# Scaling local-attention probabilities on GpSimd, and key projections ahead of query projections

## The chip, the cores and the metric

The kernel runs on one core of one Trainium2 chip. The metric is the device time of one execution in microseconds (us), lower is better. Engines are named TensorE (PE), VectorE (DVE), ScalarE (ACT), GpSimd (POOL) and SyncE (SP, which here only issues DMAs). Each has its own instruction queue and works through it in order; a `wait_ge` on a semaphore holds up everything behind it on that engine.

## The reference

Three blocks one after another, for a batch of 2 sequences of 768 tokens and 512 channels, all in float32:

```python
def reference(q, k, v, moe, moe2):
    # 1. local attention, 8 heads of 64: window |i-j| < 16, and 24 block summaries
    k_sum = k.reshape(B, H, nb, 32, D).max(axis=3)
    v_sum = v.reshape(B, H, nb, 32, D).mean(axis=3)
    a = softmax([mask(scale * q @ k.T), scale * q @ k_sum.T + log(32)])
    x = a @ [v, v_sum]                         # -> (B, 768, 512)
    # 2. mixture of 4 attention experts (head size 64), causal, top 2 of 4
    w = softmax over the 2 largest of x @ w_gate
    out = sum_e w[e] * (softmax(causal(scale * (x @ wq[e]) @ (x @ wk[e]).T)) @ (x @ wv[e]) @ wo[e])
    # 3. token mixing and channel mixing
    u = out + (relu(out.T @ w_tok1) @ w_tok2).T
    return u + relu(u @ w_ch1) @ w_ch2
```

## The kernel before

Matrix products that need full precision are done as three fp32r products: each operand is split into a high part (a rounding copy) and a low part (the value less its high part), and high x high, high x low and low x high are summed. ACT mostly makes high parts from PSUM ("hi"), DVE the low parts ("lo"). The weights are split by POOL, in 8 chunks: wv with the gate, wq, wk, wo, two of tok1, two of tok2. They go through a staging buffer `raw` with two halves, so SP loads chunk n only when chunk n-2 has been split (`c_lo`).

The work of one sequence (`sequence(b, more)`, written once for each engine) is an order written out by hand:

1. **Local attention**, 12 units u of 128 queries by 4 heads (u // 6 is the head group q, u % 6 the tile t). Unit u: PE scores (`a_scores`), DVE maximum (`a_maxima`, L1086), ACT four exponentials that also give the sums (`a_exps`, L862), DVE sum + 1e-9 and reciprocal (L1091, L1094) and the scaling of the 128x480 probabilities (L1096, signals `a_norm`), PE transposes (`a_transpose`, L558), copies to SBUF by DVE (L1104) and ACT (L895), PE values (`a_values`), and hi (L901) and lo (L1111) of the result. The step k of the loop takes scores and maximum of unit k, the scaling of unit k-1, the transposes of unit k-2 and the values of unit k-3. Block maxima of the keys (`key_maxima`, L1223, with the fill L1231), scaled key windows (`key_windows` on ACT, L875) and block sums of the values (`value_sums`, L1237) for head group 1 are made at k = 3 to 6. The pairs of heads 0 and 1 of the next sequence get theirs at the end of the expert loop of the sequence before. The block means go from PE through ACT into `VW` and by DMA (`place_means`) further.
2. **Expert projections.** `m_value` gives values and gate logits of each of the six 128-token tiles, `m_project(b, g)`, g = 0 to 7, queries or keys of one half of the tokens (384) and one pair of experts: twelve 128x384 products. Its number says what it is: `n, key, pair = g // 4, (g // 2) % 2, g % 2`. Evicting queries takes two instructions on ACT (L912) and two on DVE (L1125), keys four and four. `gate` is a chain of small DVE instructions with one exponential on ACT in the middle.
3. **Expert loop**, 16 units (`UNITS`; unit 0 is tile 0 with all 4 experts, unit 1 tile 1, units 2 and 3 tile 2 with two experts each, and so on). Scores, DVE maximum (L1177), ACT exponentials (L929), transposes (L662), copies (L1188), values, weights (`m_weights`), output projection. The scores of unit 0 wait for projections 0 to 3, those of unit 4 (the first of tile 3) for all eight; the scores of unit u also wait for the exponentials of unit u-2. PE issues the scores of units 0 and 1 between the last projections.
4. **Token mixing**, during which the scores of the next sequence's first units are already made. After both sequences, four groups of channel mixing, nearly all PE.

In the first sequence POOL paces its first three splits by `a_norm`:

```python
PACED = ((3, 4, 5), (6, 7, 8), (9, 10, 11))
```

chunk n's high part after unit PACED[n][0] is scaled, its two low halves after the next two.

Of the kernel before, what the change touches and what calls it, by code (L numbers as in the profile page):

```python
# [8 lines left out]
F32 = mybir.dt.float32  # L9
F32R = mybir.dt.float32r  # L10
BF16 = mybir.dt.bfloat16
ALU = mybir.AluOpType
# [3 lines left out]
P = 128  # L16
# [11 lines left out]
NW = S // HALF  # L28
# [44 lines left out]

PACED = ((3, 4, 5), (6, 7, 8), (9, 10, 11))
Q_FIRST = 3 * P

DIRECT = (4, 2)
# [28 lines left out]
def program(nc, qT_d, kT_d, vw_d, vT_d, wq_d, wk_d, wv_d, wg_d, wo_d, tok1_d, tok2_d, ch1_d, ch2_d, out_d):  # L106
    with ExitStack() as ctx:
# [21 lines left out]
        sumA = sb("sumA", [P, 4, 4], F32)  # L129
        denA = sb("denA", [P, 2, 4], F32)  # L130
        ksum = sb("ksum", [P, PAIRS, NB], F32)
# [299 lines left out]
        def _(pool):  # L431
# [43 lines left out]

            def split_paced(n):

                (srcs, hi, lo, _) = chunks[n]
                landed[n % 2] += 16 * len(srcs)
                pool.wait_ge(w_raw[n % 2], landed[n % 2])  # L480
                src = raw[:, n % 2, 0:KD * hi.shape[-1]].rearrange("p (k n) -> p k n", k=KD)
                pool.wait_ge(a_norm, PACED[n][0] + 1)
                pool.tensor_copy(hi[:, :, :], src).then_inc(c_hi, 1)
                pool.wait_ge(c_hi, n + 1)
                for i in range(2):
                    pool.wait_ge(a_norm, PACED[n][1 + i] + 1)
                    part = slice(i * KD // 2, (i + 1) * KD // 2)
                    last = pool.tensor_tensor(lo[:, part, :], src[:, part, :], hi[:, part, :].bitcast(F32), ALU.subtract)
                last.then_inc(c_lo, 1)
# [366 lines left out]
        def _(act):  # L856
# [47 lines left out]
            def m_project_hi(b, g):  # L904

                n, key, pair = g // 4, (g // 2) % 2, g % 2
# [77 lines left out]
            def sequence(b, more):  # L984
# [32 lines left out]
                for k in range(2, MU + 3):  # L1017
# [30 lines left out]
            act.wait_ge(a_zero, 1)  # L1048
            act.activation(sumA[:, 0, 0:1], denA[:, 0, 0:1], ACT.Exp)
            for i in range(3):  # L1050
# [28 lines left out]
        def _(dve):  # L1079
            def a_maxima(b, u, before=None):  # L1080
# [8 lines left out]
                if before is not None:  # L1089
                    dve.wait_ge(a_exp, b * NU + (before + 1))  # L1090
                    dve.tensor_scalar(denA[:, 0, :], sumA[:, before % 4, :], 1e-9, None, ALU.add).then_inc(a_den, 1)  # L1091
# [22 lines left out]
            def m_project_lo(b, g):  # L1114

                n, key, pair = g // 4, (g // 2) % 2, g % 2
                toks = slice(n * GS, (n + 1) * GS)
# [100 lines left out]

            def key_maxima(b, pairs):

                for r in pairs:
                    dve.wait_ge(ld_k[r], b * 16 + 16)
                    dve.tensor_reduce(ksum[:, r, :].rearrange("p (w i) -> p w i", i=2),  # L1223
                                      KP[:, r, WINDOW:WINDOW + S].rearrange("p (w i j) -> p w i j", w=NW, i=2),
                                      AX.X, ALU.max).then_inc(a_ksum, 1)
                if b > 0 and pairs[0] == PAIRS // 2:
                    for t in range(NUS):
                        dve.wait_ge(st_u[t], b * 16)
                for r in pairs:
                    dve.wait_ge(a_ksum, b * PAIRS + (r + 1))  # L1230
                    dve.tensor_scalar(KW[:, r, :, WK:KC], ksum[:, r, :].unsqueeze(1).broadcast_to([P, NW, NB]),  # L1231
                                      SCALE, None, ALU.mult).then_inc(a_kfill, 1)

# [37 lines left out]
            def sequence(b, more):  # L1271
                for k in range(2, NU + 3):
# [10 lines left out]
                    if k in KEYS_AT:  # L1283
                        key_maxima(b, (2 + KEYS_AT.index(k),))
                    if k in SUMS_AT:
# [19 lines left out]
                m_project_lo(b, 7)  # L1305
                advance(gate_steps, 3)
                for k in range(2, MU + 3):
# [44 lines left out]

            dve.memset(denA[:, 0, 0:1], 0.0)
            dve.memset(KP[:, :, 0:WINDOW], 0.0)
# [15 lines left out]
            fill(mask_m[second, 0:2, 0:WK], 0.0)  # L1370
            key_maxima(0, (0, 1))
            a_maxima(0, 0)
# [64 lines left out]
```

## Time and profile before

| | |
|---|---|
| median of 3 runs | 499.69 us (499.27 to 501.33) |
| profiled execution | 501.26 us, of it a span of 499.2 us from first to last instruction |
| mean granted TensorE clock | 0.956 |
| PE busy | 455.3 us, 91% of the span |
| DVE busy | 249.4 us, 50% |
| ACT busy | 193.0 us, 39% |
| POOL busy | 28.8 us, 6% |
| chain that ended last | PE 72%, DVE 16%, ACT 5%, issue 4%, DMA 2% |

The profile is of one execution. Busy is the time in which an engine had an instruction running; the chain is followed back from the last instruction, at each step to what released it. The granted clock is the share of TensorE's full speed: 1 is 2.4 GHz, 0.5 is 1.2 GHz.

### The profile page before, as it was taken

How to read it: one execution, taken by the hardware profiler on the slowest of the kernel's cores; microseconds unless marked ns; L12 is line 12 of the kernel's file. 1: busy time of each engine (PE TensorE's matmuls, PEld its weight loads, DVE VectorE, ACT ScalarE, POOL GpSimd, SP SyncE). 2: the span in 40 equal slices, each digit the busy share in tenths (PEclk: the TensorE clock that was granted, in tenths of full speed). 3: DMA queues.
4: the chain of work that ended last, by engine and by line, in shares of the span. 5: the costliest groups of instructions: out<-in, count | busy, mean ns of one | idle time of the engine just before them, and what ended most of it. 6: DMA issues, size and time to landing. Idle time of an engine off the chain costs nothing.

```text
span 499.2 us, 8337 instructions
## 1 busy us (share of the span) xinstructions
PE 455.3 (91%) x3247; PEld 386.1 (77%) x3247; DVE 249.4 (50%) x512; ACT 193.0 (39%) x578; POOL 28.8 (6%) x36
## 2 busy tenths in 40 slices
PE   6887994799998789947998999999999999999997
PEld 3556993588776569935876889989998899889985
DVE  6886274688649972746996365321212122122201
ACT  6865435456426874354773244210211021002100
POOL 2056800000000000000000000000000000000000
PEclk9778998699999999986999999999999999999999
DMA  8874640000094053000000741003100220011001
GB/s 269 225 194 122 195 154 0 1 2 0 14 294 150 15 201 127 1 0 1 1 2 1 273 163 72 0 32 117 43 0 22 86 82 0 21 44 63 0 22 42
DMA packets 19267, 38.08 MB, mean 76 GB/s; under 512 B 2112, under 2 KB 7328, under 8 KB 19232
## 3 DMA queue, kind: packets, MB, share of 16 engines
q1 hardware_dynamic: 17504, 34.45, 21.9%
q10 hardware_dynamic: 1728, 3.15, 1.7%
q8 instruction: 24, 0.39, 0.3%
q14 instruction: 11, 0.09, 0.1%
HBM read 30.42 MB, written 6.29 MB: 74 GB/s over the span
## 4 chain that ended last, share of the span: by engine, by line
PE 72%; DVE 16%; ACT 5%; issue 4%; DMA 2%; SPq 1%; ACTq 0%; DVEq 0%
PE ps_s L502 35%; PE ps_t L502 23%; PE ps_o L502 5%; PE ps_x L502 4%; PE ps_t L662 3%; DVE nmaxM L1177 2%; DVE KL L1125 2%; DVE nmaxA L1086 2%; ACT KH L912 1%; ACT PM L929 1%; DVE vsum L1237 1%; DVE PTM L1188 1%; DVE PTA L1104 1%; DMA VT<-in_vT 1%; DVE XT_l L1111 1%
## 5 line engine op out<-in xcount | busy, mean ns | idle before, releaser
L502 PE MATMUL ps_s<-UT_h,ch_h 128*128 128x384 f32 x192 | 65.0, 338 | 0.0
L502 PE MATMUL ps_s<-UT_h,ch_l 128*128 128x384 f32 x192 | 64.9, 338 | 0.0
L502 PE MATMUL ps_s<-UT_l,ch_h 128*128 128x384 f32 x192 | 64.9, 338 | 0.0
L1065 ACT ACTIVATE HID_h<-ps_s 128x384 fp32r<-128x384 f32 x48 | 23.6, 492 | 94.5 <-PE ps_s L502 94.5
L1386 DVE SCALAR_TENSOR_TENSOR HID_l<-ps_s,HID_h 128x384 fp32r<-128x384 f32 x48 | 26.8, 557 | 66.5 <-ACT HID_h L1065 66.5
L502 PE MATMUL ps_t<-ch_h,HID_h 128*128 128x512 f32 x144 | 56.7, 394 | 0.0
L502 PE MATMUL ps_t<-ch_h,HID_l 128*128 128x512 f32 x144 | 56.2, 390 | 0.0
L502 PE MATMUL ps_t<-ch_l,HID_h 128*128 128x512 f32 x144 | 56.1, 389 | 0.0
L1394 DVE TENSOR_TENSOR OS<-ps_t,UR 128x512 f32<-128x512 f32 x12 | 8.3, 692 | 83.6 <-PE ps_t L502 83.6
L929 ACT ACTIVATE PM<-ps_s,nmaxM 128x128 f32<-128x128 f32 (+5 forms) x48 | 30.1, 634 | 25.1 <-DVE nmaxM L1177 24.8
L862 ACT ACTIVATE PA<-ps_s,nmaxA 128x120 f32<-128x120 f32 x96 | 33.4, 372 | 9.3 <-DVE nmaxA L1086 9.3
L502 PEld LDWEIGHTS ps_s<-UT_h,ch_h 128*128 128x128 f32 x192 | 36.0, 188 | 0.4 <-DVE UT_l L1257 0.3
L502 PEld LDWEIGHTS ps_s<-UT_l,ch_h 128*128 128x128 f32 x192 | 36.1, 188 | 0.1
L502 PEld LDWEIGHTS ps_s<-UT_h,ch_l 128*128 128x128 f32 x192 | 36.1, 188 | 0.0
L662 PE MATMUL ps_t<-ident,PM 128*128 128x128 f32 x168 | 25.4, 291 | 11.1 <-DVE PTM L1188 10.5
L502 PE MATMUL ps_s<-KH,QS 128*128 128x512 f32 (+3 forms) x64 | 25.8, 408 | 9.0 <-ACT PM L929 9.0
L502 PEld LDWEIGHTS ps_t<-ch_h,HID_l 128*128 128x128 f32 x144 | 27.0, 188 | 5.8
L502 PEld LDWEIGHTS ps_t<-ch_l,HID_h 128*128 128x128 f32 x144 | 27.1, 188 | 5.3
L502 PEld LDWEIGHTS ps_t<-ch_h,HID_h 128*128 128x128 f32 x144 | 27.0, 188 | 5.3
L1177 DVE TENSOR_REDUCE nmaxM<-ps_s 128x1 f32<-128x640 f32 (+5 forms) x28 | 26.6, 952 | 5.9 <-PE ps_s L502 5.7
L662 PEld LDWEIGHTS ps_t<-ident,PM 128*128 128x128 f32 x168 | 19.9, 151 | 12.2 <-ACT PM L929 10.8
L502 PE MATMUL ps_o<-PTM,VE 128*64 128x128 f32 x336 | 23.7, 286 | 1.1 <-DVE PTM L1188 1.1
(197 smaller groups left out, 896.6 us busy)
## 6 DMA issues: line engine op xcount, KB each, us to landing
VW<-in_vw SPq DMA_DIRECT2D x12, 384.0 KB, 8.2
KP<-in_kT SPq DMA_DIRECT2D x8, 384.0 KB, 6.9
VT<-in_vT SPq DMA_DIRECT2D x8, 384.0 KB, 6.0
u_rows<-US ACTq DMA_DIRECT2D x12, 256.0 KB, 2.6
ch_raw<-in_ch SPq DMA_DIRECT2D x4, 768.0 KB, 6.6
US<-u_rows SPq DMA_DIRECT2D x4, 768.0 KB, 6.3
ch_raw<-in_ch SPq DMA_DIRECT2D x12, 256.0 KB, 4.7
UR<-u_rows SPq DMA_DIRECT2D x4, 768.0 KB, 4.6
```

The lines of the kernel that those rows point to most:

```text
L502: return pe.matmul(out, lhsT, rhs, start=start, stop=stop)
L662: last = pe.transpose(ps_t[:, at_ // 512, at_ % 512:at_ % 512 + P], PM[:, u % 3, at_:at_ + P], ident[:, :])
L862: last = act.activation(PA[:, u % 3, j, :], ps_s[u % 2][:, j % 2, (j // 2) * KC:(j // 2 + 1) * KC], ACT.Exp, bias=nmaxA[:, u % 4, j:j + 1] ...
L912: last = act.activation((KH if key else QS)[own[(i + to) % 2], 2 * pair + i, n * GS:(n + 1) * GS], project_bank[g][own[i], :], ACT.Copy, s ...
L929: last = act.activation(PM[:, u % 3, part], ps_s[u % 2][:, :, :].rearrange("p a c -> p (a c)")[:, part], ACT.Exp, bias=nmaxM[:, t, e:e + 1 ...
L1065: act.activation(HID_h[:, m, :], bank[m % 4][:, 0:GS], ACT.Relu).then_inc(g_hh, 1)
L1086: dve.tensor_reduce(nmaxA[:, u % 4, :].rearrange("p (j r) -> p r j", r=2), ps_s[u % 2][:, :, 0:2 * KC].rearrange("p r (j c) -> p r j c", j=2),
L1104: dve.tensor_copy(PTA[:, u % 2, 0:2, :].rearrange("p j q -> p (j q)"), ps_t[0:KC, 0, 0:2 * P]).then_inc(a_pt0, 1)
L1125: last = dve.scalar_tensor_tensor(out, project_bank[g][own[i], :], 1.0 if key else SCALE, hi, ALU.mult, ALU.subtract)
L1177: dve.tensor_reduce(nmaxM[:, t, experts[0]:experts[0] + n], ps_s[u % 2][:, :, :].rearrange("p a c -> p (a c)")[:, 0:n * stride] .rearrange ...
L1386: dve.scalar_tensor_tensor(HID_l[:, m, :], bank[m % 4][:, 0:GS], 0.0, HID_h[:, m, :].bitcast(F32), ALU.max, ALU.subtract).then_inc(g_hl, 1)
L1394: dve.tensor_tensor(OS[:, j, :], bank[4 + j % 2], UR[:, j, :], ALU.add).then_inc(g_o, 1)
```

## The change

1. The scaling of the local probabilities leaves DVE for POOL, for all 24 units. DVE still makes the reciprocal, now in one of two buffers.
2. POOL splits only wv (high and low halves after the scaling of units 6, 7, 8) and wq (8, 9, 10) between scalings; wk and all others follow after unit 11.
3. Among the second-half projections the keys come before the queries. The scores of units 0 and 1 keep their places on PE between them.
4. DVE runs 10 of the gate's steps before the low part of projection 4, and makes the maximum of unit 0 after that of projection 4, that of unit 1 after projection 5, the weights of tile 0 after projection 6, and the low part of projection 7 only after the maximum of unit 2 and a copy. ACT takes the gate's exponential ahead of projection 4.
5. All four key maxima of the next sequence, two with their fills, are spread over the steps 4, 6, 8, 10 of the expert loop, and its key windows over the steps 5, 7, 9. In the second sequence's attention only the fills of pairs 2 and 3 are left.

```diff
-PACED = ((3, 4, 5), (6, 7, 8), (9, 10, 11))
+PACED = ((6, 7, 8), (8, 9, 10))
+PROJECTIONS = [(0, 0, 0), (0, 0, 1), (0, 1, 0), (0, 1, 1), (1, 1, 0), (1, 1, 1), (1, 0, 0), (1, 0, 1)]
+NEXT_KEYS_AT = (4, 6, 8, 10)
+NEXT_CUT_AT = (5, 7, 9)
...
@@ gpsimd @@
+            def normalise(b, u):
+                pool.wait_ge(a_den, b * (2 * NU) + (2 * u + 2))
+                pool.tensor_tensor(PA[:, u % 3, :, :], PA[:, u % 3, :, :],
+                                   denA[:, u % 2, 1, :].unsqueeze(2).broadcast_to([P, 4, KC]), ALU.mult).then_inc(a_norm, 1)
...
-            split_paced(0)
-            split_paced(1)
-            split_paced(2)
-            pool.wait_ge(a_norm, NU)
-            for n in range(3, N_TOK2):
+            for u in range(NU):
+                normalise(0, u)
+                for n in range(len(PACED)):
+                    if u in PACED[n]:
+                        split_step(n, PACED[n].index(u))
+            for n in range(len(PACED), N_TOK2):
                 split(n)
+            for b in range(1, B):
+                for u in range(NU):
+                    normalise(b, u)
@@ tensor, scalar and vector: m_project, m_project_hi, m_project_lo @@
-                n, key, pair = g // 4, (g // 2) % 2, g % 2
+                n, key, pair = PROJECTIONS[g]
@@ scalar, sequence @@
+                act.wait_ge(m_g, b * NGATE + 3)
+                act.activation(gate_e[:, :, :], gate_x[:, :, :], ACT.Exp).then_inc(m_ge, 1)
                 m_project_hi(b, 4)
                 m_project_hi(b, 5)
-                act.wait_ge(m_g, b * NGATE + 3)
-                act.activation(gate_e[:, :, :], gate_x[:, :, :], ACT.Exp).then_inc(m_ge, 1)
...
-                if more:
-                    for i in range(3):
-                        key_windows(b + 1, 0, i)
+                    if more and k in NEXT_CUT_AT:
+                        key_windows(b + 1, 0, NEXT_CUT_AT.index(k))
@@ vector, a_maxima @@
-                    dve.reciprocal(denA[:, 1, :], denA[:, 0, :]).then_inc(a_den, 1)
-                    dve.wait_ge(a_den, b * (2 * NU) + (2 * before + 2))
-                    dve.tensor_tensor(PA[:, before % 3, :, :], PA[:, before % 3, :, :],
-                                      denA[:, 1, :].unsqueeze(2).broadcast_to([P, 4, KC]), ALU.mult).then_inc(a_norm, 1)
+                    if b * NU + before >= 2:
+                        dve.wait_ge(a_norm, b * NU + before - 1)
+                    dve.reciprocal(denA[:, before % 2, 1, :], denA[:, before % 2, 0, :]).then_inc(a_den, 1)
@@ vector, sequence @@
                 gate_steps = gate(b)
+                advance(gate_steps, 10)
                 m_project_lo(b, 4)
-                advance(gate_steps, 2)
+                m_maxima(b, 0)
                 m_project_lo(b, 5)
-                advance(gate_steps, 2)
-                m_maxima(b, 0)
+                m_maxima(b, 1)
                 m_project_lo(b, 6)
-                m_maxima(b, 1)
-                advance(gate_steps, 3)
-                m_project_lo(b, 7)
-                advance(gate_steps, 3)
+                m_weights(b, 0)
                 for k in range(2, MU + 3):
...
-                    if k + 1 in SPREAD_AT:
+                    if k + 1 in SPREAD_AT[1:]:
                         m_weights(b, SPREAD_AT.index(k + 1))
-                    if 2 <= k <= MU + 1:
+                    if k <= MU + 1:
                         m_to_sbuf(b, k - 2)
+                    if k == 2:
+                        m_project_lo(b, 7)
...
-                if more:
-                    key_maxima(b + 1, (0, 1))
+                    if more and k in NEXT_KEYS_AT:
+                        pair = NEXT_KEYS_AT.index(k)
+                        key_maxima(b + 1, pair)
+                        if pair < PAIRS // 2:
+                            fill_maxima(b + 1, pair)
```

## Rows read from the trace of the kernel before

**Rows 1.** Stretches: us, busy and instructions by engine, granted clock, DMA share, GB/s.

```profile
core 0: us, PE busy (x) PEld busy (x) DVE busy (x) ACT busy (x) POOL busy (x), PEclk, DMA share, GB/s
71.00:94.00 23.00, 13.26 (x79) 11.25 (x77) 14.21 (x34) 10.66 (x34) 0.00 (x0) 0.77 0.00 0
94.00:139.00 45.00, 43.58 (x349) 34.11 (x346) 32.18 (x60) 23.96 (x62) 0.00 (x0) 0.97 0.06 20
208.00:231.00 23.00, 13.25 (x80) 11.33 (x78) 14.31 (x35) 10.60 (x34) 0.00 (x0) 0.76 0.00 0
231.00:276.00 45.00, 42.36 (x344) 33.02 (x341) 35.74 (x66) 27.06 (x66) 0.00 (x0) 0.97 0.03 9
```

**Rows 2.** Stretches, inside the hole of the first sequence.

```profile
84.00:90.00 6.00, 1.55 (x6) 0.75 (x5) 4.33 (x12) 1.95 (x6) 0.00 (x0) 0.50 0.00 0
```

**Rows 3.** Chain that ended last, 70 to 100: start, us, what.

```profile
74.60 1.51 ACT PM L929 x8
...
80.29 1.23 DVE nmaxM L1177
...
81.54 1.93 ACT PM L929 x8
...
88.36 0.96 DVE nmaxM L1177
...
94.23 2.38 PE ps_s L502 x6
```

**Rows 4.** Timeline of PE, 71 to 84.

```profile
71.82 0.39 PE L502 MATMUL ps_o<-XT_h,wk_h 128*128 128x384 f32 x1
...
73.98 0.28 PE L502 MATMUL ps_s<-KH,QS 128*128 128x256 f32 x1
...
75.36 0.42 PE L502 MATMUL ps_x<-XT_h,wk_h 128*128 128x384 f32 x1
...
77.55 0.34 PE L502 MATMUL ps_s<-KH,QS 128*128 128x384 f32 x1
...
83.53 0.69 PE L502 MATMUL ps_s<-KH,QS 128*128 128x384 f32 x1 [4.48 <-ACT PM L929]
```

**Rows 5.** Groups of DVE, whole span: the scaling.

```profile
L1096 DVE TENSOR_TENSOR PA<-PA,denA 128x480 f32<-128x480 f32 x24 | 16.7, 698 | 0.8
```

**Rows 6.** Groups of ACT and DVE, whole span: evictions of projections.

```profile
L912 ACT ACTIVATE KH<-ps_o 64x384 fp32r<-64x384 f32 x8 | 3.9, 486 | 0.1
...
L1125 DVE SCALAR_TENSOR_TENSOR KL<-ps_o,KH 64x384 fp32r<-64x384 f32 x8 | 4.4, 555 | 6.9 <-ACT KH L912 6.9
```

**Rows 7.** Groups of DVE: the longest kind of gate step.

```profile
L1157 DVE TENSOR_TENSOR gate_gt<-gate_gt,gate_eq 128x96 f32<-128x96 f32 x2 | 0.5, 259 | 0.1
```

**Rows 8.** Timeline of PE at the end of the first expert loop.

```profile
137.81 0.39 PE L502 MATMUL ps_s<-X_h,tok_l 128*128 128x512 f32 x1
138.32 0.50 PE L502 MATMUL ps_x<-wo_h,OT_h 128*128 128x512 f32 x1
```

**Rows 9.** Groups of POOL, whole span.

```profile
L488 POOL TENSOR_TENSOR wq_l<-raw,wq_h 128x512 fp32r<-128x512 f32 x2 | 2.6, 1288 | 2.5 <-DVE PA L1096 2.5
...
L474 POOL TENSOR_TENSOR wo_l<-raw,wo_h 128x1024 fp32r<-128x1024 f32 x1 | 2.4, 2377 | 0.1
...
L472 POOL CAST wo_h<-raw 128x1024 fp32r<-128x1024 f32 x1 | 1.0, 1036 | 0.0
```

**Rows 10.** Timeline of ACT, second sequence: end of unit 5.

```profile
166.23 0.47 ACT L862 ACTIVATE PA<-ps_s,nmaxA 128x120 f32<-128x120 f32 x1
```

**Rows 11.** Timeline of PE, second sequence.

```profile
170.75 0.62 PE L502 MATMUL ps_t<-ident,vsum 128*24 128x128 f32 x4 [0.52 <-DVE vsum L1237]
...
175.59 0.62 PE L558 MATMUL ps_t<-ident,PA 128*120 128x128 f32 x4 [0.54 <-DVE PA L1096]
...
184.34 0.36 PE L502 MATMUL ps_s<-wv_h,XT_h 128*128 128x260 f32 x1 [0.84 <-DVE XT_l L1111]
```

**Rows 12.** Timeline of DVE: a small sum beside POOL.

```profile
43.13 0.86 DVE L1091 TENSOR_SCALAR denA<-sumA 128x4 f32<-128x4 f32 x1
```

**Rows 13.** Timeline of POOL in the same time.

```profile
42.70 1.28 POOL L488 TENSOR_TENSOR wk_l<-raw,wk_h 128x512 fp32r<-128x512 f32 x1 [1.07 <-DVE PA L1096]
```

More of the change, by code:

```diff
@@ L129, in program @@
         sumA = sb("sumA", [P, 4, 4], F32)
-        denA = sb("denA", [P, 2, 4], F32)
+        denA = sb("denA", [P, 2, 2, 4], F32)
         ksum = sb("ksum", [P, PAIRS, NB], F32)
@@ L474, in split, with split_step @@
                 pool.tensor_tensor(lo_ap, src, hi_ap.bitcast(F32), ALU.subtract).then_inc(c_lo, 1)
-            def split_paced(n):
+            def normalise(b, u):
+                pool.wait_ge(a_den, b * (2 * NU) + (2 * u + 2))
+                pool.tensor_tensor(PA[:, u % 3, :, :], PA[:, u % 3, :, :],
+                                   denA[:, u % 2, 1, :].unsqueeze(2).broadcast_to([P, 4, KC]), ALU.mult).then_inc(a_norm, 1)
+            def split_step(n, i):
                 (srcs, hi, lo, _) = chunks[n]
-                landed[n % 2] += 16 * len(srcs)
-                pool.wait_ge(w_raw[n % 2], landed[n % 2])
                 src = raw[:, n % 2, 0:KD * hi.shape[-1]].rearrange("p (k n) -> p k n", k=KD)
[L482 to L489, printed above, removed]
-            split_paced(0)
-            split_paced(1)
-            split_paced(2)
-            pool.wait_ge(a_norm, NU)
-            for n in range(3, N_TOK2):
+                if i == 0:
+                    landed[n % 2] += 16 * len(srcs)
+                    pool.wait_ge(w_raw[n % 2], landed[n % 2])
+                    pool.tensor_copy(hi[:, :, :], src).then_inc(c_hi, 1)
+                    return
+                if i == 1:
+                    pool.wait_ge(c_hi, n + 1)
+                part = slice((i - 1) * KD // 2, i * KD // 2)
+                last = pool.tensor_tensor(lo[:, part, :], src[:, part, :], hi[:, part, :].bitcast(F32), ALU.subtract)
+                if i == 2:
+                    last.then_inc(c_lo, 1)
+            for u in range(NU):
[4 more added lines that the diff above has]
+            for n in range(len(PACED), N_TOK2):
                 split(n)
+            for b in range(1, B):
+                for u in range(NU):
+                    normalise(b, u)
         @block.tensor
@@ L904, in m_project_hi @@
             def m_project_hi(b, g):
-                n, key, pair = g // 4, (g // 2) % 2, g % 2
+                n, key, pair = PROJECTIONS[g]
                 act.wait_ge(m_p, b * 8 + (g + 1))
@@ L1048, in _ @@
             act.wait_ge(a_zero, 1)
-            act.activation(sumA[:, 0, 0:1], denA[:, 0, 0:1], ACT.Exp)
+            act.activation(sumA[:, 0, 0:1], denA[:, 0, 0, 0:1], ACT.Exp)
             for i in range(3):
@@ L1090, in a_maxima @@
                     dve.wait_ge(a_exp, b * NU + (before + 1))
-                    dve.tensor_scalar(denA[:, 0, :], sumA[:, before % 4, :], 1e-9, None, ALU.add).then_inc(a_den, 1)
+                    dve.tensor_scalar(denA[:, before % 2, 0, :], sumA[:, before % 4, :], 1e-9, None,
+                                      ALU.add).then_inc(a_den, 1)
                 if before is not None:
                     dve.wait_ge(a_den, b * (2 * NU) + (2 * before + 1))
-                    dve.reciprocal(denA[:, 1, :], denA[:, 0, :]).then_inc(a_den, 1)
-                    dve.wait_ge(a_den, b * (2 * NU) + (2 * before + 2))
-                    dve.tensor_tensor(PA[:, before % 3, :, :], PA[:, before % 3, :, :],
-                                      denA[:, 1, :].unsqueeze(2).broadcast_to([P, 4, KC]), ALU.mult).then_inc(a_norm, 1)
+                    if b * NU + before >= 2:
+                        dve.wait_ge(a_norm, b * NU + before - 1)
+                    dve.reciprocal(denA[:, before % 2, 1, :], denA[:, before % 2, 0, :]).then_inc(a_den, 1)
             def a_to_sbuf(b, u):
@@ L1114, in m_project_lo @@
             def m_project_lo(b, g):
-                n, key, pair = g // 4, (g // 2) % 2, g % 2
+                n, key, pair = PROJECTIONS[g]
                 toks = slice(n * GS, (n + 1) * GS)
@@ L1217, in m_x2_lo, with key_maxima, fill_maxima @@
                                   ALU.subtract).then_inc(m_xl, 1)
[L1219 to L1226, printed above, removed]
+            def key_maxima(b, r):
+                dve.wait_ge(ld_k[r], b * 16 + 16)
+                dve.tensor_reduce(ksum[:, r, :].rearrange("p (w i) -> p w i", i=2),
+                                  KP[:, r, WINDOW:WINDOW + S].rearrange("p (w i j) -> p w i j", w=NW, i=2),
+                                  AX.X, ALU.max).then_inc(a_ksum, 1)
+            def fill_maxima(b, r):
+                dve.wait_ge(a_ksum, b * PAIRS + (r + 1))
+                if b > 0 and r == PAIRS // 2:
                     for t in range(NUS):
                         dve.wait_ge(st_u[t], b * 16)
[L1229 to L1232, printed above, removed]
+                dve.tensor_scalar(KW[:, r, :, WK:KC], ksum[:, r, :].unsqueeze(1).broadcast_to([P, NW, NB]),
+                                  SCALE, None, ALU.mult).then_inc(a_kfill, 1)
             def value_sums(b, pairs):
@@ L1283, in sequence @@
                     if k in KEYS_AT:
-                        key_maxima(b, (2 + KEYS_AT.index(k),))
+                        pair = PAIRS // 2 + KEYS_AT.index(k)
+                        if b == 0:
+                            key_maxima(b, pair)
+                        fill_maxima(b, pair)
                     if k in SUMS_AT:
@@ L1351, in fill @@
                 dve.memset(out, value).then_inc(c_mask, 1)
-            dve.memset(denA[:, 0, 0:1], 0.0)
+            dve.memset(denA[:, 0, 0, 0:1], 0.0)
             dve.memset(KP[:, :, 0:WINDOW], 0.0)
@@ L1370, in _ @@
             fill(mask_m[second, 0:2, 0:WK], 0.0)
-            key_maxima(0, (0, 1))
+            for r in range(2):
+                key_maxima(0, r)
+            for r in range(2):
+                fill_maxima(0, r)
             a_maxima(0, 0)
```

## The prediction, made before the result was known

> **What bounds the kernel now.** I read the stretch table first. It puts the stages of the two sequences (one per batch element) next to each other, and the reader is to see where TensorE (PE) is not busy: in the 23 us from 71 to 94 it works 13.26 us at a granted clock of 0.77, and the same 23 us come again at 208 to 231, while the loop behind each of them keeps PE busy for 43.58 and 42.36 of 45 us [rows 1]. Inside that hole, from 84 to 90, PE works 1.55 us of 6 at a clock of 0.50, the lower of its two levels, 1.2 GHz [rows 2]. The chain of waits then says who holds it: no PE work, but VectorE (DVE) and ScalarE (ACT) handing each other one small step after the other, the maximum of unit 0, its exponentials, a key eviction, the maximum of unit 1, its exponentials, another key eviction, and only at 88.36 the maximum of unit 2 [rows 3]. PE had finished its last projection at about 77.6 and then idled 4.48 us for the exponentials of unit 1 [rows 4]. Work of PE waits for evictions; the four-instruction key evictions stand last.
>
> The second place is local attention. There I read the DVE and PE timelines: 24 times DVE scales the probabilities in 0.70 us, 0.58 us of its queue each since instructions overlap a little, back to back with its other work [rows 5].
>
> **The order of the last projections** (both sequences). Evicting a key half costs ACT 4 x 0.486 = 1.95 us and DVE 4 x 0.555 = 2.2 us, a query half 2 of each, 0.97 and 1.1 us [rows 6]. Before, the keys are projections 6 and 7. Worked forward in the first sequence, with the projections P, their evictions "hi" (ACT) and "lo" (DVE), scores S, maxima, exponentials, transposes T, and values V of units 0, 1, 2:
>
> A projection takes 73.98 - 71.82 = 2.16 us and S0 about 1.1, so P4 ends near 68.8 and P5 near 70.95 [rows 4]. ACT: hi4 to 70.8, hi5 to 72.9 (the gate's exponential comes before, in idle time). DVE runs the gate ahead; its dozen tiny instructions, the longest 0.26 us [rows 7], need about 2.5 us, 67.7 to 70.2, before hi4 is there: free, with 0.6 us to spare. Then lo4 to 73.1, maximum 0 (0.70) to 73.85, lo5 to 76.1, maximum 1 (1.23) to 77.35, lo6 (two instructions) to 78.5, the weights of tile 0 (0.75) to 79.25, maximum 2 (0.96) to 80.2, the copy of T0 to 80.8, lo7 to 82.0. ACT: exponentials 0 (1.51) to 75.4, hi6 to 76.4, exponentials 1 (1.93) from 77.4 to 79.3, hi7 to 80.3 [rows 3, 6]. PE: P6 71.8, S1 74.0, P7 75.4, S2 77.55 as before [rows 4]; S3 from 79.35; T1 at 80.85, 0.9 us at full clock; spreading and V0 from 82.05; S4 at 83.0. Before, S4 starts at 94.23 [rows 3]. Gain 11.2 us.
>
> Bounds: if PE stays at the lower clock from S3 on, S3, T1, spread and V0 cost 0.8 + 1.0 + 0.2 + 0.5 more, and 8.7 us are left. If the clock stays up, S4 too shrinks from 2.38 to 1.3 us and what follows it until 98.7 by a little: 12.4 us. PE has gaps of only 0.3 to 0.5 us in my schedule, so I expect the upper clock, but I forgot no hand-off only if all goes well: I take 11.2. The second sequence has the same stage 137 us later [rows 1], so twice: **-22.4 us** (17.4 to 24.8).
>
> **The next sequence's keys** move from the loop's end into units 4 to 10: DVE gets 4 x 0.87 us of maxima and 2 x 0.26 us of fills, 4.0 us in all, ACT three times 0.83 us. What they leave frees nothing: at the end PE ran first-mixing products up to 138.2 and began the last output projection at 138.32 [rows 8], so the maxima there were already covered. In the loop, the second sequence shows the price of more such work: its DVE is busy 35.74 against 32.18 us, and PE loses 1.2 us of 45 [rows 1]. A third of a microsecond for each, so 4.0 us cost **+1.3 us** (0 to 2.5). The loads they need are issued some 35 us ahead; SP's queue reaches them perhaps 3 us later than before: covered.
>
> **Scaling on GpSimd (POOL).** No row shows this multiplication there. The nearest are POOL's subtractions: 1.288 us for 512 columns, 2.377 for 1024, that is 0.2 + 2.13 ns a column, 1.22 us for 480 [rows 9]. Below, a cast's rate gives 0.49 us; above, the 2.38 us of the whole 1024. I take 1.22, since it reads two operands as the subtractions do. The Trainium skill speaks against the move: GPSIMD Engine Reference, section Engine selection, gives two-input elementwise work to VectorE, with GpSimd about twice as slow; the rows agree (1.22 against 0.70), and by its factor the term would be 1.4 us, which changes the sum little.
>
> Where a longer scaling matters: exponentials of unit k (1.5) -> sum and reciprocal (0.46) -> scaling n -> transpose (0.62) -> ACT's copy (0.35) -> exponentials of unit k+2, hand-offs 0.12. Half of 3.05 + n is the time per unit: 2.13 us at n = 1.22. PE itself needs about 2.15 a unit, and the steady units run at 2.2 now. So in the steady part the move is worth about nothing either way. It pays where DVE has sums besides.
>
> Second sequence: ACT is full up to 166.7, when the exponentials of unit 5 end [rows 10]; nothing before that gets earlier. Then DVE's last value sum can end at 168.6, for two scalings less in front of it, and the transpose before the means moves from 169.6 to 168.35; the means run at 168.9 and not 170.75, T7 at 174.0 and not 175.59 [rows 11]. Three steady units keep that; the last scaling no longer stands ahead of the subtraction which the first value projection awaits, so it starts at 182.0 and not 184.34 [rows 11]: **-2.3 us** (0 to -3.5).
>
> First sequence: the value loads, queued behind the placed means, hold DVE until 25.2, so two or so scalings less win 0.8 us from there. Against that, POOL now also has wv and wq to split between scalings. DVE's tiny sum, 0.16 us alone, took 0.86 us while POOL subtracted: it ended with POOL's instruction [rows 12, 13]. With a 1.28 us half behind each scaling of units 7 to 10 that sum waits 0.8 us in some four units. I get the first value projection at 45.6 against 45.71: **0** (-1.5 to +2.5). wk is then split by about 50.3; projection 2 wants it at 58. The last weight part comes near 64, its first user at 78.5: covered.
>
> **Sum**: -22.4 + 1.3 - 2.3 + 0 = -23.4 us. Against the profiled execution (501.26 us: its span of 499.2 and 2.1 around it) that is 477.9. That execution is 1.6 us above the median of 499.69, so the forecast is 476.3 us.
>
> **Rivals.**
> *A. The clock stays low* through the entry: 17.4 in place of 22.4, so 481.3 us. For it: PE fell after an idle of 4.5 us, and other, shorter stops in attention also saw it low. Against: the gaps left are short. 0.15.
> *B. POOL is dear*: n near 2.0, because it also waits for DVE, gives 2.53 us a unit, 0.33 x 24 = 8 us more and no 2.3: 486.6 us. For it: the blocked 0.86 us. The Trainium skill, SBUF — State Buffer, section Who interferes with whom, calls this an exclusive lock held for the whole instruction; the two rows agree. Against: DVE's other work in a unit reads PSUM, and ran undisturbed beside POOL. 0.13.
> *C. Slower than before*: the same chain with n above 3.1 us: from there on (n + 3.05)/2 - 2.2, 0.88 us x 24, eats the 21.1 us of the other two terms; at n = 3.6, 505.6 us. No POOL row of this width comes near. 0.04.
> *D. The entry changes nothing*, because the maximum of unit 2 still waits for something I overlooked (the last weight part, now ahead of it in DVE's queue): only -2.3 and +1.3 remain, 498.7 us. 0.03.
> The forecast's case, 470 to 480.5, has 0.65.
>
> **Range.** The low end takes the best of each term, 24.8 + 3.5 + 1.5 = 29.8 off and nothing for the keys: 470. The high end takes in A and B's nearer half: 486. Half a per cent (2.5 us) is about what a measurement of this kernel can tell from no change: faster 0.93, same 0.03 (D), slower 0.04 (C).
>
> **What would show it.** The maximum of unit 2 starts some 9 us earlier, between 79 and 80; PE's clock is near 1 between S1 and S5; PE's hole in each entry shrinks from 23 to 12 us. POOL's scaling takes 1.2 us; the first value projection of the second sequence comes 2 us sooner after the first scores; in the first sequence it comes no sooner. The prediction fails if units last over 2.4 us in the steady part (B), or if the DVE queue behind the advanced gate or weights stops on a wait for POOL (D).

## The result, and the profile after

The changed kernel takes 477.19 us (median of 4 runs, 475.72 to 477.67) against 500.34 us of the kernel before: a ratio of 0.9533 with a 95% interval of 0.950 to 0.9565, 23 us less. The forecast was 476.3 us, 23.4 us less. The profiled execution has a span of 475.8 us.

First the stretch table of the changed kernel, which answers to [rows 1, 2]:

```profile
core 0: us, PE busy (x) PEld busy (x) DVE busy (x) ACT busy (x) POOL busy (x), PEclk, DMA share, GB/s
...
84.00:90.00 6.00, 5.71 (x44) 4.03 (x42) 5.65 (x12) 3.36 (x9) 0.00 (x0) 1.00 0.01 3
...
71.00:94.00 23.00, 21.60 (x163) 17.00 (x163) 21.18 (x39) 16.72 (x52) 0.00 (x0) 1.00 0.00 1
```

From 71 to 94 PE now works 21.60 us and not 13.26, at a clock of 1.00 and not 0.77; from 84 to 90, 5.71 us of 6 in place of 1.55. The hole is gone.

The chain of waits of the changed kernel in that place, which answers to [rows 3]:

```profile
72.63 0.69 DVE nmaxM L1191
...
75.64 1.23 DVE nmaxM L1191
...
76.90 0.55 DVE QS L1139
77.46 0.56 DVE QS L1139
...
78.47 0.43 DVE raw L1214
...
78.93 0.96 DVE nmaxM L1191
...
80.63 1.06 PE ps_t L677 x8
...
82.78 1.34 PE ps_s L517 x6
```

The three maxima start at 72.6, 75.6 and 78.9; the hand schedule had them at 73.1, 76.1 and 79.25. The scores of unit 4 start at 82.8 (forecast 83.0, before 94.23) and take 1.34 us, at the upper clock, where they had taken 2.38. From the first maximum to the third no ACT step is left in the chain, between the second and the third only the low part of a query projection (QS) and the weights of tile 0: the evictions that followed each exponential before now lie beside DVE's work.

In attention of the second sequence, the same three moments as in [rows 11], PE timeline of the changed kernel:

```profile
159.42 0.62 PE L517 MATMUL ps_t<-ident,vsum 128*24 128x128 f32 x4 [0.17 <-DVE vsum L1251]
...
164.25 0.65 PE L573 MATMUL ps_t<-ident,PA 128*120 128x128 f32 x4 [0.53 <-POOL PA L483]
...
172.30 0.36 PE L517 MATMUL ps_s<-wv_h,XT_h 128*128 128x260 f32 x1 [0.28 <-DVE XT_l L1125]
```

And the scaling on POOL, groups of the changed kernel, in place of [rows 5]:

```profile
L483 POOL TENSOR_TENSOR PA<-PA,denA 128x480 f32<-128x480 f32 x24 | 23.7, 987 | 117.2 <-DVE denA L1111 117.2
```

It takes 0.99 us, not 1.22.

To see where the time goes in every kernel below, I take from each trace five moments: V, the first value product of a sequence (PE timeline); M, the maximum of unit 2 (DVE timeline); O, the last normalisation of the expert loop (L1207 before). V', M', O' are those of the second sequence. The columns are the stretches between them, in us of each profiled execution.

| kernel | to V | V to M | M to O | O to V' | V' to M' | M' to O' |
|---|---|---|---|---|---|---|
| before | 45.71 | 42.65 | 46.99 | 48.99 | 41.14 | 48.41 |
| changed | 45.11 | 33.82 | 47.24 | 46.13 | 32.30 | 45.92 |
| changed, a second execution | 44.65 | 32.29 | 47.25 | 46.14 | 32.29 | 45.93 |
| entry alone | 45.62 | 34.64 | 43.90 | 49.03 | 32.30 | 45.59 |
| scaling alone | 44.57 | 41.14 | 46.30 | 46.77 | 41.15 | 47.49 |
| changed, keys back | 45.34 | 32.28 | 43.91 | 46.57 | 32.30 | 45.91 |
| changed, scaling doubled | 50.49 | 33.20 | 47.26 | 49.18 | 33.26 | 45.93 |
| changed, keys a step later | 44.81 | 32.30 | 44.60 | 46.10 | 32.31 | 45.92 |
| changed, queries first | 45.54 | 32.74 | 49.52 | 46.14 | 32.75 | 46.93 |
| keys first alone | 46.05 | 41.09 | 45.94 | 49.05 | 41.20 | 47.84 |
| keys back, sums on POOL | 45.09 | 32.30 | 43.49 | 46.56 | 32.29 | 44.45 |
| and weight splits on POOL | 44.54 | 33.81 | 43.47 | 46.56 | 32.30 | 43.77 |

One thing must be known to read the columns V to M: the 24 products of the first two value projections take 3.12 us in some executions and 4.64 in others, with the same program. The section on the hardware has the rows. Where it happened, the column stands 1.5 us higher (33.8 beside 32.3, and 42.65 beside 41.14). In the profile of the entry alone they took 5.46 us in the first sequence, which puts its 34.64 at 2.3 above 32.3; with the scaling doubled they took 4.0 in both. It is not put down to the change.

### The profile page after: what moved, and what is told of

Same layout as the page of the kernel before. It is cut to its first block, busy times and chain, and to the rows that moved or that the text cites. A ratio compares the mean times of both kernels' runs of the same rounds, so it can differ in the third digit from the quotient of the medians.

```text
span 475.8 us, 8348 instructions
## 1 busy us (share of the span) xinstructions
PE 448.0 (94%) x3247; PEld 380.9 (80%) x3247; DVE 235.9 (50%) x488; ACT 193.0 (41%) x578; POOL 51.5 (11%) x59
## 4 chain that ended last, share of the span: by engine, by line
PE 76%; DVE 12%; ACT 4%; issue 3%; POOL 2%; DMA 2%; SPq 1%; DVEq 0%; ACTq 0%; POOLq 0%
PE ps_s L517 37%; PE ps_t L517 24%; PE ps_x L517 5%; PE ps_o L517 5%; DVE nmaxM L1191 2%; PE ps_t L677 2%; DVE KL L1139 2%; ACT PA L877 1%; POOL PA L483 1%; DVE PTM L1202 1%; PE ps_t L573 1%; DMA VT<-in_vT 1%; DVE ksum L1236 1%; ACT KH L927 1%; DVE US L1260 1%
## 5 line engine op out<-in xcount | busy, mean ns | idle before, releaser
L1079 ACT ACTIVATE HID_h<-ps_s 128x384 fp32r<-128x384 f32 x48 | 23.6, 492 | 94.5 <-PE ps_s L517 94.5
L483 POOL TENSOR_TENSOR PA<-PA,denA 128x480 f32<-128x480 f32 x24 | 23.7, 987 | 117.2 <-DVE denA L1111 117.2
L517 PEld LDWEIGHTS ps_s<-UT_l,ch_h 128*128 128x128 f32 x192 | 36.1, 188 | 0.1
L981 ACT ACTIVATE UT_h<-ps_o 128x512 fp32r<-128x512 f32 x8 | 4.8, 597 | 50.8 <-PE ps_o L756 47.8
L677 PE MATMUL ps_t<-ident,PM 128*128 128x128 f32 x168 | 23.3, 275 | 1.9 <-DVE PTM L1202 1.2
L573 PE MATMUL ps_t<-ident,PA 128*120 128x128 f32 x96 | 16.9, 303 | 8.7 <-POOL PA L483 8.6
```

Source lines behind the costliest of these rows:

```text
L483: pool.tensor_tensor(PA[:, u % 3, :, :], PA[:, u % 3, :, :], denA[:, u % 2, 1, :].unsqueeze(2).broadcast_to([P, 4, KC]), ALU.mult).then_in ...
L517: return pe.matmul(out, lhsT, rhs, start=start, stop=stop)
L573: last = pe.transpose(ps_t[0:KC, j // 2, (j % 2) * P:(j % 2 + 1) * P], PA[:, u % 3, j, :], ident[:, :])
L677: last = pe.transpose(ps_t[:, at_ // 512, at_ % 512:at_ % 512 + P], PM[:, u % 3, at_:at_ + P], ident[:, :])
L981: act.activation(UT_h[:, :, j * P:(j + 1) * P], turn_bank[j % 2][:, :].rearrange("p (k s) -> p k s", k=KD), ACT.Copy).then_inc(g_uh, 1)
L1079: act.activation(HID_h[:, m, :], bank[m % 4][:, 0:GS], ACT.Relu).then_inc(g_hh, 1)
```

## The experiments

The first four were timed together on one chip, with the kernel before at 499.67 us.

**The entry alone.** The kernel before with `PROJECTIONS`, the early gate, and DVE's and ACT's new order; scaling and keys as before.

```diff
+                advance(gate_steps, 10)
                 m_project_lo(b, 4)
-                advance(gate_steps, 2)
+                m_maxima(b, 0)
                 m_project_lo(b, 5)
...
```

> The kernel before with the new entry into the expert loop alone (order of projections, of the gate, of the maxima and of the evictions); scaling stays on DVE, keys stay at the loop's end. Theory: the entry is worth 10.8 us a sequence up to the scores of unit 4 and about 1 us more behind them by the upper clock, 21.6 to 23.7 us in all, so 477 to 479 us. Rival: the reordered entry needs the relieved DVE of the full change; then at most 17 us are gained, 483 us or more.

Measured: 477.63 us, ratio 0.9563 (0.9528 to 0.9598), 22 us less, within the expected 477 to 479 us. The rival that it needs the relieved DVE falls. The table shows two parts: V' to M' shrinks from 41.14 to 32.30 us, 8.8, and the loops behind it from 46.99 to 43.90 and 48.41 to 45.59, 3.1 and 2.8 more: 11.8 us a sequence. Of the 3.1, 0.7 are the weights of tile 0, which now stand ahead of M and not behind it. Nearly all the rest is the clock: PE no longer starts the loop at the lower level, and the eight transposes ahead of unit 4's scores take 1.06 us where they took 1.94, those scores 1.33 where they took 2.38.

**The scaling alone.** The kernel before with the scaling and the new pacing on POOL.

```diff
+            def normalise(b, u):
+                pool.wait_ge(a_den, b * (2 * NU) + (2 * u + 2))
+                pool.tensor_tensor(PA[:, u % 3, :, :], ...)
...
-PACED = ((3, 4, 5), (6, 7, 8), (9, 10, 11))
+PACED = ((6, 7, 8), (8, 9, 10))
```

> The kernel before with the scaling on POOL and the new pacing of the splits alone. Theory: 0.6 us in the first sequence, about 2 in the second, so 497.5 to 498.5 us. Rival: DVE's sums waiting for POOL eat the gain, 500 us or more. Rival: the scaling is a main source of the gain, 493 us or less.

Measured: 494.85 us, ratio 0.9923 (0.9885 to 0.9961), 3.9 us less by the ratio and 4.8 by the medians. Neither rival holds, but the theory, 0.6 and about 2 us, was too low. Attention of the second sequence (O to V') gives 2.2 us, that of the first 1.1. The loops, M to O, are 0.7 and 0.9 us shorter, which the edit does not touch. The difference stands in the scores of unit 4 and the transposes behind them, where the clock returned sooner than in the kernel before. In the first sequence, in place of the last of [rows 3]:

```profile
91.58 1.99 PE ps_s L517 x6
```

The six transposes behind them take 0.66 us and not 0.93. In the second sequence the scores take 1.48 in place of 2.37. Whether the scaling brings that about or the execution, one profile of each does not tell.

**The keys back.** The changed kernel with the maxima and windows where they were.

```diff
-                    if more and k in NEXT_KEYS_AT:
-                        pair = NEXT_KEYS_AT.index(k)
-                        key_maxima(b + 1, pair)
...
+                if more:
+                    for r in range(2):
+                        key_maxima(b + 1, r)
```

> The changed kernel with the key maxima and windows of the next sequence back at the loop's end and in the second sequence's attention. Theory: spreading them costs 2 to 3.2 us in the first expert loop and gives back at most 1 us in the attention behind it, so this kernel takes 474.5 to 476.5 us. Rival: the spreading pays, since the key maxima would stand before the last output projection and in attention: 478 us or more.

Measured: 474.06 us, ratio 0.9511 (0.9478 to 0.9543), where the changed kernel had 0.9533 and, with the next group, 0.9522. The intervals overlap, so the sign rests on the stretches: the first loop takes 43.91 us and not 47.24 (3.3 less), the attention behind it 46.57 and not 46.13 (0.4 more). Spreading the keys costs 2.9 us in all by stretches, 1.8 and 3.1 by the medians beside the changed kernel's two, but only 0.5 to 1.1 by the ratios. My forecast had 1.3.

**The scaling doubled.** The changed kernel with one more multiplication of the same size, into scratch, ahead of each scaling. It computes nothing that is used.

```diff
             def normalise(b, u):
...
+                if b * NU + u > 0:
+                    pool.wait_ge(a_norm, b * NU + u)
+                pool.tensor_tensor(PA2[:, :, :], PA[:, u % 3, :, :], <the same reciprocals>, ALU.mult)
                 pool.tensor_tensor(PA[:, u % 3, :, :], ...)
```

> The changed kernel with a second multiplication of the same size (into scratch) ahead of each scaling on POOL, so that n doubles from 0.99 to about 2.0 us. Theory (half of 3.05 + n a unit): 2.5 us in place of 2.15 in 12 to 20 units, so 4 to 8 us more, 481 to 485 us. Rival: the scaling has slack of a whole unit, under 1 us more. Rival B of the prediction, POOL blocks DVE widely: over 10 us more.

Measured: 485.65 us, ratio 0.9738 (0.9708 to 0.9768), 10.2 to 10.8 us more than the changed kernel by that kernel's two ratios. That is above the theory's 8 and just over rival B's 10. The two attention stages hold 8.4 to 8.9 of it, and about 1 us stands in each V to M, where PE was again at the lower clock for a while. POOL's timeline in the steady units of the second sequence:

```profile
174.13 0.99 POOL L486 TENSOR_TENSOR PA<-PA,denA 128x480 f32<-128x480 f32 x1 [1.10 <-DVE denA L1116]
175.08 0.99 POOL L488 TENSOR_TENSOR PA<-PA,denA 128x480 f32<-128x480 f32 x1
176.38 0.99 POOL L486 TENSOR_TENSOR PA<-PA,denA 128x480 f32<-128x480 f32 x1 [0.32 <-DVE denA L1116]
177.33 0.98 POOL L488 TENSOR_TENSOR PA<-PA,denA 128x480 f32<-128x480 f32 x1
```

The scaling two units before that of 175.08 starts at 169.80: 5.28 us for two units, 2.64 for one. The chain model gives (3.05 + 1.95) / 2 = 2.5. In the changed kernel's steady units POOL starts every second scaling 4.33 and 4.54 us apart, 2.2 a unit, where the model gives 2.0 and PE's own work 2.15. So the model holds within 0.2 us a unit. At n = 0.99 PE's work bounds and not the chain; by the model the chain takes over at n = 1.25, an estimate. Doubled, the scaling costs the second sequence's attention 3.0 us and the first, where POOL has splits between, 5.4 to 5.8. In the second sequence it was no wide blocking of DVE by POOL, as rival B has it, but the longer scaling itself: there only two of DVE's twelve sums wait, 0.50 and 0.78 us long where they take 0.16 alone, and the two key fills last 0.45 and 1.00 us for 0.31, as long as in the changed kernel (0.46 and 1.00).

The next four ran together, the kernel before at 499.94 us.

> The changed kernel again, beside the next three on the same chip: 0.950 to 0.957 of the kernel before.

Measured: 475.88 us, ratio 0.9522 (0.9477 to 0.9566).

**The keys a step later.**

```diff
-NEXT_KEYS_AT = (4, 6, 8, 10)
+NEXT_KEYS_AT = (5, 7, 9, 11)
```

> The changed kernel with the next sequence's key maxima one step later, at 5, 7, 9 and 11 and not 4, 6, 8 and 10. Theory: the 3.35 us that the first expert loop lost come from the place, since each maximum stands right ahead of the low part (L1225) that the output projection awaits; one step later they stand ahead of work with slack and the loop takes at most 45.5 us from the maximum of unit 2 to its last normalisation, not 47.2, and the whole 1.7 us or more less. Rival: it is the amount of work, wherever it stands; then the loop stays within 0.7 us of 47.2.

Measured: 473.50 us, ratio 0.9468 (0.9424 to 0.9512), 2.4 us under the changed kernel beside it. The first loop falls from 47.25 to 44.60 us with the same work in it, under the theory's 45.5 and far from the rival's 47.2. Of the 3.3 us that the keys cost there, 2.7 were the place. The chain of waits of the changed kernel shows the place:

```profile
94.26 0.60 DVE US L1260
94.86 0.87 DVE ksum L1236
95.73 0.02 issue
95.75 0.31 DVE KW L1245
96.06 0.34 DVE OT_l L1225
96.41 0.04 issue
96.45 1.65 PE ps_x L517 x6
```

PE waits with the output projection (ps_x) for the low part OT_l, and a key maximum with its fill stands ahead of it in DVE's queue. From M to O key maxima are on this chain three times, for 2.7 us (with the one fill, 3.0). The output projections are issued at steps 4, 6, 8 and 10 plus one: the very steps that the keys were put behind. One step later, DVE's timeline:

```profile
92.03 0.68 DVE L1260 TENSOR_TENSOR US<-X_h,X_l 128x512 f32<-128x512 f32 x1
92.63 0.42 DVE L1225 TENSOR_TENSOR OT_l<-OX,OT_h 128x256 fp32r<-128x256 f32 x1
...
95.05 0.94 DVE L1236 TENSOR_REDUCE ksum<-KP 128x24 f32<-128x768 f32 x1
```

**The queries first.** The changed kernel with `PROJECTIONS` in the old order, all else as changed.

> The changed kernel with the queries projected first again, as before; the new order of the gate, maxima, weights and evictions stays. Theory, from the same hand schedule: scores of unit 4 start 1.4 us later than in the changed kernel in each sequence, so 2 to 3.5 us more in all; most of the gain belongs to the order in which DVE and ACT work. Rival: keys first is what pays; then half or more of the gain goes, 10 us more or worse.

Measured: 481.00 us, ratio 0.9622 (0.957 to 0.9673), 5.1 us more than the changed kernel beside it. The rival falls (10 us or more), but 5.1 is above the theory's 3.5. The scores of unit 4 start 37.6 us after V', against 36.1: the 1.5 us of the schedule. Its chain has the key eviction that is in the way again. What waits for it first is the spreading of tile 0's weights (ps_x L691): it writes the bank in which projection 7 lies, and waits until its low part is made.

```profile
206.70 0.95 DVE nmaxM L1191
207.65 0.60 DVE PTM L1202
208.25 0.46 DVE KL L1139
...
209.86 0.57 DVE KL L1139
210.43 0.14 issue
210.57 0.41 PE ps_x L691 x2
210.98 0.59 PE ps_o L517 x8
211.57 1.33 PE ps_s L517 x6
```

In the first sequence they start 2.2 us later after V, and take 2.15 us and not 1.33; from their start to O it is 0.6 us longer. From 80 to 86 the granted clock is 0.72 there, against 1.00 from 208 to 214: behind the longer wait PE was at the lower clock for a while in the first sequence and not in the second, and the theory had no term for that. 0.9 us of the 5.1 stand before V, which nothing in the edit explains.

**The sums on POOL.** The kernel with keys back, and with the twelve sums US = X_h + X_l (L1260) moved to POOL, which is idle in the expert loops.

```diff
+            def sum_x2(b, t):                      # on gpsimd
+                pool.wait_ge(m_xl, b * TQ + (t + 1))
+                if b > 0:
+                    pool.wait_ge(st_u[t], b * 16)
+                pool.tensor_tensor(US1[t][:, :], X2_h[:, t, :].bitcast(F32), X2_l[:, t, :].bitcast(F32), ALU.add).then_inc(m_xn, 1)
```

> The kernel with the keys back at the loop's end, and with the twelve sums of the two parts of the output projection (L1260) on POOL instead of DVE, to see whether the idle POOL can take more. Theory: DVE stands on the chain of the expert loop with these sums, 0.6 us each; 1 to 3 us less than with the keys back alone, 0.945 to 0.950 of the kernel before. Rival: DVE's low parts with two operands in SBUF wait for POOL's sum of 1.1 us and the gain is gone, 0.951 or more.

Measured: 471.14 us, ratio 0.9425 (0.9382 to 0.9468), under the expected 0.945; the rival falls. The gain over the keys back is 0.4 us in the first loop and 1.5 in the second, where DVE also splits channel weights. Those 1.9 us are less than the 2.9 between the medians of the two groups; the rest is not placed.

The last group, the kernel before at 500.16 us.

**Keys first alone.** The kernel before with only the table `PROJECTIONS`.

> The kernel before with nothing but the order of the last projections changed: keys ahead of queries. Theory: with the old order on DVE (low part of projection 7 ahead of the maximum of unit 2) the same hand schedule brings that maximum only 1.5 us forward in each sequence, so 496 to 498 us, 0.992 to 0.997 of the kernel before. Rival: keys first alone is the gain, 485 us or less.

Measured: 496.02 us, ratio 0.9914 (0.989 to 0.9939), 4.1 us less. The maximum of unit 2 comes 1.56 us earlier in the first sequence (both executions with the slower value projections). V' to M' is 41.20, as before, but here with the slower value projections, which cost 1.5: the same gain. The loops behind are 1.05 and 0.57 us shorter; there the scores of unit 4 take 1.62 and 1.77 us and not 2.38, the clock again. This makes 4.7 us by stretches for the 4.1. Its chain shows why the order alone gives no more:

```profile
82.44 1.93 ACT PM L931 x8
...
85.34 0.55 DVE QS L1127
...
85.90 0.56 DVE QS L1127
...
86.49 0.18 DVE gate_s L1165
...
87.14 0.96 DVE nmaxM L1179
```

The last eviction, now two instructions and not four, still stands ahead of the maximum of unit 2, behind the exponentials of unit 1.

**Weight splits on POOL.** The kernel with the sums on POOL, with the twelve low halves of the first channel weights there too.

```diff
+            for k in range(2, MU + 3):             # on gpsimd
+                if k - 1 in SPLIT_AT:
+                    ch1_lo(SPLIT_AT[k - 1])
+                if k - 2 in TURN_AT:
+                    sum_x2(B - 1, TURN_AT.index(k - 2))
```

> The kernel with keys back and the sums on POOL, and with the twelve low halves of the first channel weights (L1263) on POOL too. Theory: the second expert loop takes 44.45 us from the maximum of unit 2 to its last normalisation in that kernel, 43.5 in the first sequence, and DVE's share of the splits is the difference; it goes to 43.7 and the whole to 0.5 to 1 us less, 0.941 of the kernel before. Rival: POOL's 1.27 us pieces, now two for each step, block DVE's low parts with two SBUF operands; then the loop takes 45 us or more.

Measured: 470.18 us, ratio 0.9395 (0.9371 to 0.942), the fastest of all; over the sums alone the step is within the intervals. M' to O' is 43.77 us, as expected 43.7. The rival is seen, but it is small. DVE's timeline, then POOL's, of this kernel:

```profile
227.50 1.30 DVE L1251 TENSOR_TENSOR OT_l<-OX,OT_h 128x256 fp32r<-128x256 f32 x1
```

```profile
227.23 1.29 POOL L513 TENSOR_TENSOR US<-X_h,X_l 128x512 f32<-128x512 f32 x1
```

OT_l, 0.41 us elsewhere, lasts until POOL's sum has ended and 0.3 us more. In the whole second loop six of DVE's instructions last longer beside POOL: OT_l twice (0.51 and 1.30 us), the small sum denM three times (0.37, 0.62 and 1.19 us, 0.16 alone) and the weights raw once (1.33 us, 0.42 alone), 3.6 us of DVE's queue in all, and yet the loop is 0.7 us shorter.

**Two probes of POOL's price.** Neither's extra results are used, and each ran once, the first in this group (475.56 us), the second later on another chip (480.58 us beside 498.79 for the kernel before).

> The changed kernel with fifteen extra POOL instructions on 128x480 during channel mixing, three of each kind one after another: multiplication by a broadcast operand, by a full one, subtraction of either, and subtraction of a full one into fp32r. They tell why the scaling took 0.99 and not 1.22 us. Theory one: an operand of one number per 120 columns is cheap to read, so both broadcast forms take 0.99 and the full ones 1.2. Theory two: rounding to fp32r costs, so only the last takes 1.2. Theory three: the operation counts, multiplications 0.99, subtractions 1.2.

Measured: all twelve into float32 took 1.38 us on average, the three into fp32r 1.46. None took 0.99, so none of the three theories holds. The next probe stood where the scalings stand.

> The changed kernel with one more POOL instruction ahead of each scaling in the second sequence's attention, on the same probabilities and into scratch: in turn a multiplication by the reciprocals, a multiplication by a full operand, a subtraction of the reciprocals, a subtraction of a full operand, three of each. The earlier fifteen, during channel mixing, took 1.34 to 1.48 us whatever their kind, the scalings in attention 0.99. Theory one, the kind of operand counts: both with the reciprocals take 0.99, both full ones 1.2. Theory two, the operation counts: 0.99 for both multiplications, 1.2 for both subtractions. Theory three, it is the place (what the other engines do meanwhile): all four take 0.99.

```profile
L489 POOL TENSOR_TENSOR PA<-PA,denA 128x480 f32<-128x480 f32 x3 | 3.0, 987 | 79.6 <-DVE denA L1124 79.6
L495 POOL TENSOR_TENSOR PA<-PA 128x480 f32<-128x480 f32 x3 | 3.0, 987 | 3.8 <-DVE denA L1124 3.8
L493 POOL TENSOR_TENSOR PA<-PA,denA 128x480 f32<-128x480 f32 x3 | 3.0, 987 | 2.3 <-DVE denA L1124 2.3
L491 POOL TENSOR_TENSOR PA<-PA 128x480 f32<-128x480 f32 x3 | 3.0, 986 | 2.4 <-DVE denA L1124 2.4
```

The groups are, from the top, multiplication by the reciprocals, subtraction of a full operand, subtraction of the reciprocals, multiplication by a full operand: 0.99 us each. Neither the operation nor the kind of operand sets the price; but the full operand was the probabilities themselves here, the same tile read twice, so two separate tiles were not tried in attention. And "the place" is no full answer, since the split of wq ran between the scalings of the first sequence at 1.28 us for 512 columns. Its fp32r result does not make the difference: the sums US in the expert loops, into float32, took 1.28 us for 512 columns too. What is left, separate tiles, the buffers' positions and the work around them, these runs do not tell apart.

## Why the prediction was right

By its own terms:

- **The order of the last projections, -22.4 us.** Right in mechanism and size. The schedule worked out from rows came within 0.5 us at each of its three maxima and within 0.3 at the scores of unit 4, where V itself was 0.6 us earlier than before. The entry alone is worth 22 us by its ratio, 23.6 by its stretches. From V' to the scores of unit 4 it is 10.85 us shorter (47.0 to 36.15, the changed kernel the same), where the forecast had 11.2; the scores themselves give 1.05 more at the upper clock, which the 11.2 left out and only its upper bound, 12.4, had. The clock returned to 1.00, as assumed, so rival A falls. What I could not say was how the gain splits: the order of keys and queries gives 1.5 us of schedule in each sequence, with the old order behind it or the new one; by measured time the swap was worth 4.1 and 5.1 us, part of it clock. The rest belongs to DVE's and ACT's order. That most of this comes from the last eviction, no longer ahead of the maximum of unit 2, follows from the chains; the early gate, the early maxima and the late eviction were not tried one by one.
- **The keys, +1.3 us.** The sign was right, the size was not: 3.3 us in the loop, 0.4 given back in attention. This is the step that failed: I priced the extra work by its amount, "a third of a microsecond for each", from how the second loop stands to the first [rows 1], and in the chain it stood with nearly its full length ahead of the low part that PE waits for. The work a step later cost 0.7 us. I had the list of steps and DVE's order within a step, and did not ask what stands next in the queue.
- **The scaling, second sequence, -2.3 us.** Its attention became 2.9 us shorter; 0.4 of that are the keys, so 2.4. The means came at 159.42, the transposes of unit 7 (T7) at 164.25, V' at 172.30: after O, 33.25, 38.1 and 46.1 us, where before it was 35.4, 40.2 and 49.0. The forecast's -1.85 at the means is -2.15, its -1.6 at T7 -2.15. The keys' 0.4 are in these too.
- **The scaling, first sequence, 0.** V came at 45.11 and 44.65 in two executions of the changed kernel, 0.6 to 1.1 us earlier than 45.71; the price of the scaling was 0.99 and not 1.22, which the two probes do not explain. Such differences also lie between executions of one kernel: V stands anywhere from 43.04 to 45.54 in the profiles of the changed kernel and of those that share its first attention stage. The wait that I expected is there. DVE's timeline of the changed kernel, then POOL's:

```profile
37.83 0.94 DVE L1105 TENSOR_SCALAR denA<-sumA 128x4 f32<-128x4 f32 x1
```

```profile
37.45 1.29 POOL L498 TENSOR_TENSOR wv_l<-raw,wv_h 128x520 fp32r<-128x520 f32 x1
```

The sum of 0.16 us again ends with POOL's instruction. Four sums of units 8 to 11 last 0.67, 0.94, 0.31 and 0.90 us, as forecast "some four units". What the forecast left out is that the kernel before paid for this too: five of its sums last 0.24 to 0.86 us, and one scaling 1.62 and not 0.66 us. DVE's waits for POOL come to 2.5 us there and to 2.2 in the changed kernel.

- **The sum.** -23.6 - 2.4 - 0.6 + 2.9 = -23.7 us by stretches, -23.2 by medians, -23.4 forecast. The total is closer than its parts: the entry gave 1.2 us more than its term and the keys cost 1.6 more. That the two errors cancel is luck.
- **Rivals.** B's price, n near 2.0, did not come; made by hand it gives 485.65 us (forecast 486.6). C would need more than that again. D: the weights of tile 0 never waited for POOL; its last split ends at 64.5, their first instruction starts at 78.06.

## What to carry to other kernels

When two engines hand each other small steps, write their two queues side by side, with durations from the trace, and move what nobody waits for behind what the next engine needs: here that was worth 22 of 23 us, together with the swap of keys and queries, for which 4.1 and 5.1 us were measured. Before you put extra work "into the slack" of a queue, look at the instruction right behind it and at who waits for it; one step later the same work cost 0.7 us in place of 3.3. An idle engine can take work at a worse price per element, as long as the doubled price is tested against the loop in which it stands.

## What the runs showed of the hardware

**The clock of the same program differs from one execution to the next.** The chain of waits of the changed kernel at the first value projection, in two executions:

```profile
44.98 0.14 issue
45.11 4.64 PE ps_s L517 x24
```

```profile
44.51 0.14 issue
44.65 3.12 PE ps_s L517 x24
```

and their stretch from 45 to 50 us:

```profile
45.00:50.00 5.00, 4.89 (x28) 4.87 (x28) 0.30 (x1) 0.59 (x2) 4.84 (x5) 0.66 0.40 114
```

```profile
45.00:50.00 5.00, 5.00 (x54) 4.76 (x53) 0.85 (x2) 1.54 (x4) 4.84 (x4) 1.00 0.35 115
```

PE had waited 0.90 us in both, with the same program before. In one the granted clock was 0.66 over the stretch, in the other 1.00: 1.5 us that no edit explains. The clock before it was not the same either: from 30 to 35 us it was 0.82 in the first and 0.63 in the second, from 35 to 45 us 1.00 in both. The cause stays open. A difference of this size between two traces has to be looked at for its clock first.

**DVE waits for POOL only with some instructions.** Beside POOL's two-operand work, DVE's small sums (SBUF to SBUF, 0.16 us alone and up to 1.19) and OT_l (two operands in SBUF, 0.41 and 1.30) lasted until POOL had ended; the maxima from PSUM and the low parts with one operand in PSUM kept their usual 0.65 and 0.41 us. So did the reciprocal, SBUF to SBUF as well: in the changed kernel one of 0.18 us starts at 40.73, inside POOL's subtraction from 40.62 to 41.89. The Trainium skill, SBUF — State Buffer, section Who interferes with whom, lists the same kinds; every pair seen here agrees.

**POOL's price for one shape has more than one value**: 0.99 us for 128x480 in attention, whatever the operation, and 1.38 us (1.46 into fp32r) during channel mixing. The figure worked out from other shapes, 1.22 us, lay between.
